# Decay sums moved to the query bank, query turns moved behind the output, and a key copy moved to VectorE, in a three-layer kernel

## What was changed

From the third slot on the decay sums are written to `bank[2]`, after both query halves of the slot before have been copied out of it; they no longer wait for a wrap. Both query turns stand behind the output of the slot before, the first waits until ScalarE has read the sums, and the phase of slot n+5 stands between them. ScalarE's order follows: the copies of the output and of the queries and the rounding come together, and cosines, sines, the second table load and the reciprocal's logarithm come after them. VectorE copies the first half of the turned keys in every slot, where it did so only in turning slots.

```diff
         def decays(n):
-            nc.scalar.activation(eq[:, n % 2, :], bank[0][:, 0:M], ACT.Exp, scale=0.5)
-            nc.scalar.activation(ek[:, n % 2, :], bank[0][:, 0:M], ACT.Exp, scale=-0.5).then_inc(exps, 1)
+            sums = bank[0 if n < 2 else 2][:, 0:M]
+            nc.scalar.activation(eq[:, n % 2, :], sums, ACT.Exp, scale=0.5)
+            nc.scalar.activation(ek[:, n % 2, :], sums, ACT.Exp, scale=-0.5).then_inc(exps, 1)
...
# ScalarE, step(n)
-            if not turning:
-                copy_k(n, 0)
             copy_k(n, 1)
-            copy_q(n, 0)
...
+            if n > 0:
+                copy_x(n - 1)
+            copy_q(n, 0)
+            if n + AHEAD < NT:
+                round_phase(n + AHEAD, bank[0][:, 0:M])
             copy_q(n, 1)
             if turning:
                 cosines(G * (j + 1), G, folds + 2)
+                sines(G * (j + 1), G)
+                act.preload_act_table_set("natural_log_exp_and_others")
             if logging:
                 square_im(j + 3)
+                reciprocal_guess(j + 3)
             if inverting:
                 magnitude_inverse(j + 2)
             if folding:
                 fold(G * (j + 1), 2, folds + 1)
-            if n > 0:
-                copy_x(n - 1)
-            if n + AHEAD < NT:
-                round_phase(n + AHEAD, bank[0][:, 0:M])
-            if turning:
-                sines(G * (j + 1), G)
-                act.preload_act_table_set("natural_log_exp_and_others")
-            if logging:
-                reciprocal_guess(j + 3)
...
# VectorE, step(n)
-            if at_tile == 1 and j + 1 < NG:
-                copy_k(n, 0)
+            copy_k(n, 0)
...
# TensorE
         def phase(n, dst):
+            if n >= AHEAD:
+                pe.wait_ge(wrapped, n)
...
         def front_sums(n):
-            wait(pe, exps, n)
-            if n >= 2:
-                pe.wait_ge(wrapped, min(n + AHEAD - 1, NT))
-            mm(bank[0][:, 0:M], upto[:, :], tile(logd, n), start=True, stop=True).then_inc(front, 1)
+            if n < 2:
+                wait(pe, exps, n)
+                dst = bank[0]
+            else:
+                pe.wait_ge(qT_copied, 2 * n - 2)
+                dst = bank[2]
+            mm(dst[:, 0:M], upto[:, :], tile(logd, n), start=True, stop=True).then_inc(front, 1)
...
         for n in range(NT):
             turn_keys(n, 0)
             turn_keys(n, 1)
-            turn_queries(n, 0)
             if n % C < C - 1:
                 outer(n)
             if n > 0:
                 output(n - 1)
+                pe.wait_ge(exps, min(n + 2, NT))
+            turn_queries(n, 0)
+            if n + AHEAD < NT:
+                wait(pe, exps, 2)
+                phase(n + AHEAD, bank[0][:, 0:M])
             turn_queries(n, 1)
-            if n + AHEAD < NT:
-                pe.wait_ge(exps, n + 2)
-                phase(n + AHEAD, bank[0][:, 0:M])
             score(n, 0)
             score(n, 1)
```

## The computation

```python
mag = np.sqrt(a_re * a_re + a_im * a_im)
scale = np.minimum(mag, 0.999) / (mag + 1e-06)
a_re_n, a_im_n = (a_re * scale, a_im * scale)
for t in range(S):                                   # S = 768, B = 4, H = 8, D = 48
    new_re = ar * S_re - ai * S_im
    new_im = ar * S_im + ai * S_re
    kv = np.einsum('bhd,bhe->bhde', k[:, :, t], v[:, :, t])
    S_re, S_im = (new_re + kv, new_im)
    y[:, :, t] = np.einsum('bhd,bhde->bhe', q[:, :, t], S_re)
# x = y as (3072, 384)
x = ((h := x @ w_in) * np.cos(h)) @ w_out            # w_in (384, 2048)
# then every row goes to its best of 8 experts: relu(x @ w1[e]) @ w2[e], times two gates
```

## Where the time went without the edit

| | us |
|---|---|
| median of 3 runs | 1059.62 (1058.45 to 1059.64) |
| the profiled execution's own time | 1059.47 |
| its span in the profile | 1057.4 |
| PE busy | 949.2 (90%) |
| DVE busy | 551.2 (52%) |
| ACT busy | 570.9 (54%) |

### Profiler output for the unedited kernel

One profiled execution on the slowest core, in us unless ns is written; L12 is line 12 of the kernel. 1 busy time (PEld: TensorE's weight loads), 2 busy tenths in 40 slices (PEclk: granted clock), 3 DMA queues, 4 the chain that ended last, 5 costly groups with the idle time before them and its releaser, 6 DMA issues.

```text
span 1057.4 us, 22693 instructions
## 1 busy us (share of the span) xinstructions
PE 949.2 (90%) x7487; PEld 877.0 (83%) x7488; DVE 551.2 (52%) x952; ACT 570.9 (54%) x1054; POOL 257.4 (24%) x273
## 2 busy tenths in 40 slices
PE   0568888899799999999999999974799999999996
PEld 0357777788699999999999999974599999999995
DVE  4478888877675546564655565537122222322221
ACT  5677888776776666666666666640122222222221
POOL 0000000000054626262626262510122212221111
PEclk9889999999999999999999999985899999999998
DMA  9427766346366747473747374737787768770110
GB/s 172 66 49 113 115 114 108 54 83 184 117 200 219 238 138 244 133 254 121 246 132 247 130 245 134 251 109 237 248 264 246 245 193 261 250 245 30 39 39 2
DMA packets 209982, 172.26 MB, mean 163 GB/s; under 512 B 152583, under 2 KB 157762, under 8 KB 209536
## 3 DMA queue, kind: packets, MB, share of 16 engines
q1 hardware_dynamic: 202832, 160.01, 53.8%
q0 software_dynamic: 3968, 10.82, 3.2%
q10 hardware_dynamic: 3120, 0.59, 0.4%
HBM read 111.58 MB, written 61.18 MB: 163 GB/s over the span
## 4 chain that ended last, share of the span: by engine, by line
PE 76%; ACT 6%; DVE 5%; issue 5%; DMA 5%; SPq 1%; DVEq 0%; ACTq 0%; POOL 0%; POOLq 0%
PE bank L1586 19%; PE bank L1597 19%; PE bank L1726 12%; PE bank L1696 12%; DMA wexp<-expert_parts 3%; PE bank L1704 2%; PE bank L1550 2%; PE bank L1616 1%; PE bank L1490 1%; PE bank L1507 1%; PE bank L1497 1%; PE bank L1530 1%; PE bank L1672 1%; PE bank L1609 1%; DVE ai L1175 1%
## 5 line engine op out<-in xcount | busy, mean ns | idle before, releaser
L1404 DVE SCALAR_TENSOR_TENSOR rr<-bank,rr 128x384 f32<-128x384 f32 x128 | 71.4, 558 | 136.1 <-ACT rr L928 135.9
L1586 PE MATMUL bank<-x_hi,win_lo 128*128 (+1 forms) x384 | 132.9, 346 | 4.4 <-DVE range L1390 4.4
L995 ACT CAST hT_hi<-bank 128x512 fp32r<-128x512 f32 x62 | 33.3, 589 | 184.4 <-PE bank L1704 184.4
L661 POOL TENSOR_TENSOR ew_lo<-ew_raw,ew_hi 128x512 fp32r<-128x512 f32 x96 | 127.2, 1324 | 14.6 <-issue 6.8
L1597 PE MATMUL bank<-wout_hi,g_lo 128*128 128x384 f32 x384 | 128.8, 335 | 2.1 <-DVE g_lo L1409 2.1
L1586 PE MATMUL bank<-x_hi,win_hi 128*128 (+1 forms) x384 | 130.0, 339 | 0.0
L1586 PE MATMUL bank<-x_lo,win_hi 128*128 (+1 forms) x384 | 129.9, 338 | 0.0
L1597 PE MATMUL bank<-wout_hi,g_hi 128*128 128x384 f32 x384 | 128.7, 335 | 0.0
L1597 PE MATMUL bank<-wout_lo,g_hi 128*128 128x384 f32 x384 | 128.3, 334 | 0.0
L1726 PE MATMUL bank<-wexp,hT_hi 128*128 x496 | 126.6, 336 | 0.0
L659 POOL CAST ew_hi<-ew_raw 128x512 fp32r<-128x512 f32 x96 | 63.6, 663 | 251.8 <-DMA ew_raw<-in_moe_w 251.3
(11 more groups left out here) (193 smaller groups left out, 1941.0 us busy)
## 6 DMA issues: line engine op xcount, KB each, us to landing
wexp<-expert_parts SPq DMA_DIRECT2D x96, 512.0 KB, 4.7
ew_raw<-in_moe_w SPq DMA_DIRECT2D x96, 256.0 KB, 3.0
expert_parts<-ew_hi SPq DMA_DIRECT2D x96, 256.0 KB, 2.1
expert_parts<-ew_lo SPq DMA_DIRECT2D x96, 256.0 KB, 2.5
ar<-in_a_re SPq DMA_DIRECT2D x24, 192.0 KB, 4.6
qs<-in_q SPq DMA_DIRECT2D x24, 192.0 KB, 3.1
ks<-in_k SPq DMA_DIRECT2D x24, 192.0 KB, 4.0
vs<-in_v SPq DMA_DIRECT2D x24, 192.0 KB, 3.1
```

What stands on the lines that cost most here:

```text
L661: nc.gpsimd.tensor_tensor(ew_lo[:, i % PB, :], ew_raw[:, i % PB, :], ew_hi.bitcast(F32)[:, i % PB, :], ALU.subtract).then_inc(piece_split, 1)
L1404: nc.vector.scalar_tensor_tensor(out=r, in0=bank[f % HB][:, 0:GT], scalar=TURN, in1=r, op0=ALU.mult, op1=ALU.mult).then_inc(g_full, 1)
L1586: last = mm(bank[f % HB][:, 0:GT], w[:, kk, f * P:(f + 1) * P], x[:, bass.ds(g * G, G), kk, :], start=(m == 0), stop=(m == len(parts) - 1))
```

## A guess before measuring

The prediction saw no single engine as the limit from 52 to 190 us, but a ring through three. About 6 us gained there and 1 after, less 4 in the last slots, made some 3 us faster: 1057 us, between 1049 and 1065.

## On the chip

The kernel now needs 0.53% more time.

The changed kernel took 1066.24 us (median of 4 runs, 1064.41 to 1066.44) against 1059.03 us for the kernel before (4 runs, 1058.08 to 1059.64). The ratio is 1.0053, with a 95% interval of 1.0034 to 1.0072: it is slower, and 1.2 us outside the range. The profiled execution took 1064.41 us, with a span of 1062.7 us.

The account below looks back on a forecast made before the run.

Parts of the forecast that it names:

- the ring: First layer, 52 to 190 us: each slot runs through TensorE, VectorE and ScalarE, busy 116, 117 and 115 of 138 us.
- the removed link: Shared bank, 52 to 190 us: decay sums wait for the wrap, 10.7 us in twelve slots; at most that gained.
- grouping ScalarE's copies behind the output: Turning slots, up to 190 us: the grouping adds waits, say 2 us lost.
- the key copies: VectorE, 52 to 190 us: some nine more copies, about 5 us into 21 us idle, half taken as lost.
- some 6 us gained up to 190 us: First layer, 52 to 190 us: gain left after the losses from key copies and grouping, about 6 us.
- The last slots: End of first layer: second query turn waits for a copy, first key copy stands behind weight splitting; 4 us lost together.
- The strongest way to the other side: VectorE becomes the limit through extra copies and the link was hidden already: about 1064 us; slower had chance 0.34.

## Looking back

### Why the prediction was wrong

**The main cause.** The change came out slower because the wait that it removed was worth less than its length, and the waits left in the ring cost more than that, above all VectorE's wait for a square. Once in three slots ScalarE squares both parts of the decay factors, the second one behind the second query copy, in both kernels. VectorE, which sums the two squares, waits for it with the state, the wrap and the masks behind it in its queue. From 60 to 250 us, before and after (total, times, longest):
```profile
DVE logd L1144 <- ACT sq_im L725: 5.7, 5, 1.4
...
DVE logd L1141 <- ACT sq_im L725: 11.2, 5, 2.4
```
With the square alone moved ahead of the copies of output and queries, and all else as changed, the kernel took 1055.91 us: a ratio to the kernel before of 0.9968 instead of 1.0053, from slower to faster. With VectorE's sum moved behind the masks instead, and ScalarE left as changed, it took 1058.61 us (0.9985). Two different edits that take away the same wait bring back all of the loss in time. Neither is a plain undoing, since both also take away the 5.7 us that the kernel before had. An early square on the kernel before was not tried, so how much of the 0.9968 is the change's own is not known. In the profiled first layers the early square brings back 9.0 us and the later sum 4.1, so not all of the 9.0 is shown to go through this wait.

**The step that failed** was the value of the removed link, taken at the whole 10.7 us that the decay sums waited for the wrap, and beside it the price of grouping ScalarE's copies behind the output, put at 2 us. With 2.5 us for the key copies they made some 6 us gained up to 190 us. Step by step the profiles give another sum. These are ScalarE's growth factors of slot 0 and slot 18 in the kernel before, in the changed kernel, with the sums' bank moved alone, in the changed kernel with the key copies back on ScalarE, and in the changed kernel with the early square:
```profile
39.63 0.49 ACT L772 ACTIVATE eq<-bank 128x384 f32<-128x384 f32 x1
218.75 0.49 ACT L772 ACTIVATE eq<-bank 128x384 f32<-128x384 f32 x1
...
39.56 0.49 ACT L773 ACTIVATE eq<-bank 128x384 f32<-128x384 f32 x1
219.90 0.49 ACT L773 ACTIVATE eq<-bank 128x384 f32<-128x384 f32 x1
...
39.44 0.49 ACT L773 ACTIVATE eq<-bank 128x384 f32<-128x384 f32 x1
212.64 0.49 ACT L773 ACTIVATE eq<-bank 128x384 f32<-128x384 f32 x1
...
39.42 0.49 ACT L773 ACTIVATE eq<-bank 128x384 f32<-128x384 f32 x1
216.82 0.49 ACT L773 ACTIVATE eq<-bank 128x384 f32<-128x384 f32 x1
...
38.05 0.49 ACT L773 ACTIVATE eq<-bank 128x384 f32<-128x384 f32 x1
210.07 0.49 ACT L773 ACTIVATE eq<-bank 128x384 f32<-128x384 f32 x1
```
That is 179.1, 180.3, 173.2, 177.4 and 172.0 us, in a stretch somewhat longer than the forecast's. The bank alone gave 5.9 us and not 10.7; the new orders of ScalarE and TensorE on top of it cost 4.2 us and not 2; the key copies cost 2.9 us, near the 2.5 forecast. Together that is 1.2 us lost in place of 6 gained. What was not followed was which waits take the place of the removed one. With the bank alone, TensorE's query turn waited 13.6 us for the growth factors, where the sums had waited 13.3 us for the wrap, and VectorE's wait for the square had already risen to its 11.2 us (all from 60 to 250 us). The same 11.2 us went with a gain there and with a loss in the changed kernel, so the length of this wait alone doesn't set its price. These are single profiles, and another order of the parts splits the sum otherwise: on the kernel before the key copies cost 0.8 us up to slot 18.

The forecast put the 2 us of grouping in the turning slots. Whether they are the place is not shown, since it depends on where a slot is cut. Between ScalarE's growth factors the five turning slots from 4 to 16 grew by 8.3 us in all and the five logging ones from 2 to 14 shrank by 0.6; between VectorE's key products the logging slots grew by 7.6 and the turning ones shrank by 4.5.

**The gain of the link shows in the trace and not in the time.** The sums moved to the query bank alone, with the orders as before, left the time at 1061.41 us (ratio 1.0011, interval 0.9990 to 1.0033). Its profiled execution was 5.9 us ahead at slot 18 and then took 7.6 us more than the kernel before from slot 18 to slot 23, where TensorE stopped for 2.9 us with no releaser in the profile and the granted clock fell to 0.50.

**The last slots** lost 2.8 us where 4 were forecast (19.4 to 22.2 us from the last growth factor to the second layer). The forecast named two causes: the second query turn waits for a copy, and the first key copy stands on VectorE behind the splitting of weights. The last slots of the changed kernel, VectorE:
```profile
266.00 3.41 DVE L1241 SCALAR_TENSOR_TENSOR win_lo<-win_raw,win_hi 128x1536 fp32r<-128x1536 f32 x2
269.33 0.68 DVE L1200 COPY kT<-bank 96x512 f32<-96x512 f32 x1
...
272.76 3.42 DVE L1241 SCALAR_TENSOR_TENSOR win_lo<-win_raw,win_hi 128x1536 fp32r<-128x1536 f32 x2
```
The copy does stand behind the splitting of weights, as forecast. Each half alone lengthens this stretch: with the key copies moved alone on the kernel before it takes 21.6 us, with the new orders and the key copies back on ScalarE 21.0 us. The two overlap and don't add up: the two splittings start 5.95 us apart before, 6.77 us with the key copies alone, 6.59 us with the new orders without them, and 6.76 us with both.

**The strongest way to the other side** that the prediction named, VectorE becoming the limit through the copies, was not the main cause. With the key copies alone put back on ScalarE the changed kernel took 1062.96 us (ratio 1.0033, which isn't clearly apart from 1.0053). With the key copies alone moved, the kernel before lost 3.3 us (1.0031, interval 1.0012 to 1.0051), and with the early square they cost nothing that could be measured: 1055.91 us with them, 1056.45 us without. The Trainium skill's Perfetto Trace Analysis, "Identifying the Most-Contended Engine", takes the engine with the highest occupancy as the one to work on first. By that rule VectorE, 120.07 of 138 us, would have been relieved of its copies; the measurement decides, and by the ratios relieving it gave 2 us where taking away its wait gave 9. The same page's "Optimization Strategy" says to look for the gaps on that engine and for what blocks it, and with that the trace agrees: the 2.36 us gap ahead of the sum of squares in one logging slot ends with the square.

**Outside the first layer** the profiled execution lost another 1.4 us, 781.7 to 783.0 us from the first matmul of the second layer to the end. The granted clock differs there, but it is not shown to be the reason. Around that first matmul (279.66 us), in the changed kernel:
```profile
277.00:280.00 3.00, 0.34 (x1) 0.34 (x2) 0.97 (x3) 1.07 (x1) 0.00 (x0) 0.67 0.01 3
280.00:283.00 3.00, 3.00 (x10) 3.00 (x10) 0.00 (x0) 0.21 (x1) 0.00 (x0) 0.50 0.67 192
283.00:286.00 3.00, 3.00 (x14) 3.00 (x14) 0.57 (x2) 1.03 (x3) 0.00 (x0) 0.69 1.07 389
```
And in the kernel before (275.74 us):
```profile
274.00:277.00 3.00, 1.26 (x5) 1.27 (x6) 0.41 (x3) 1.28 (x1) 0.00 (x0) 0.87 0.17 12
277.00:280.00 3.00, 3.00 (x12) 3.00 (x11) 0.55 (x1) 0.49 (x1) 0.00 (x0) 0.57 0.79 281
```
The sixth figure behind the stretch's length is the mean granted clock. TensorE stood idle for 4.75 us ahead of that matmul after and 4.39 us before, and after the change the clock fell while it still stood idle. It was short by 0.33, 0.50 and 0.31 of three stretches of 3 us after, 3.4 us in all, and by 0.13 and 0.43, 1.7 us, before. But the kernel before with the key copies alone moved, and the changed kernel with them put back, were short by 1.7 us too and took 783.4 and 783.2 us from there to the end. So the 1.4 us stay open.

### What to carry to other kernels

When an order is changed on one engine, follow every instruction that slides back with it to the engine that waits for it, and ask what stands behind that waiter in its queue: a rare instruction (here one in three slots) can hold the whole ring. Removing one wait in a ring of engines that are each 83 to 85% busy pays less than the wait is long when other links take its place: here 10.7 us of wait were worth 5.9 us by slot 18, in one profile. Try the part alone, look at what the freed engine waits for next, and read the trace slot by slot: a time that did not move hid a gain and a loss of some 6 and 8 us. A copy moved to an engine has no fixed price: here it was 3 us or nothing measurable, by the order around it.

### What the runs showed of the hardware that was not expected

The start of the second layer gets one of two stretches of half clock. Counted as in the part on the time outside the first layer, four of the eight profiled kernels lost 1.7 us of full clock there and four lost 3.4 us. The length of TensorE's pause ahead of the first matmul doesn't decide which: after 4.75 us the kernel before with only the key copies moved lost 1.7 us, and after 4.38 us the changed kernel with the early square and the key copies back lost 3.4 us. The clock is at one of two levels, 1.0 or 0.5 of full speed, and the mean of a stretch lies between them. The Trainium skill's TensorE: Matmul & The Clock Gate, "What's actually happening", gives the same two states, 2.4 and 1.2 GHz; the 0.50 and 1.00 rows here agree.
